# Attention products on quarters of the TensorE array, output and next scores issued together

**Trace summary.** One profiled execution on the slowest core, in us unless ns is written; L12 is line 12 of the kernel. 1 busy time (PEld: TensorE's weight loads), 2 busy tenths in 40 slices (PEclk: granted clock), 3 DMA queues, 4 the chain that ended last, 5 costly groups with the idle time before them and its releaser, 6 DMA issues.

```text
span 1524.1 us, 19417 instructions
## 1 busy us (share of the span) xinstructions
PE 1492.6 (98%) x7216; PEld 1197.5 (79%) x7216; DVE 875.3 (57%) x1452; ACT 522.2 (34%) x893; POOL 126.3 (8%) x118
## 2 busy tenths in 40 slices
PE   5989999999999999999999999999999999999999
PEld 4767777777787777877777777888888888888887
DVE  6887887887878778788787774221222122222211
ACT  3434444444444454544444442211112111112111
POOL 5552000000000000000000760000000000000000
PEclk9999999999999999999999999999999999999999
DMA  7331111111111120201100420011010101101000
GB/s 215 89 94 52 42 43 48 41 31 58 41 48 38 31 62 21 69 21 41 48 28 0 125 69 28 14 42 56 0 55 2 53 21 34 55 0 55 7 21 28
DMA packets 70877, 69.60 MB, mean 46 GB/s; under 512 B 41664, under 2 KB 41664, under 8 KB 70848
## 3 DMA queue, kind: packets, MB, share of 16 engines
q1 hardware_dynamic: 70848, 69.23, 14.9%
HBM read 51.38 MB, written 17.83 MB: 45 GB/s over the span
## 4 chain that ended last, share of the span: by engine, by line
PE 90%; DVE 7%; ACT 2%; issue 1%; DMA 1%; SPq 0%; DVEq 0%; ACTq 0%
PE bank L330 29%; PE bank L332 28%; PE bank L331 28%; PE bank L342 2%; PE bank L370 2%; DVE gsum L700 1%; DVE gsum L697 1%; DVE gsum L703 1%; DVE probs_t L655 1%; ACT g_hi L499 1%; DVE gsum L693 1%; ACT expo L519 1%; ACT expo L517 0%; ACT logs L522 0%; DMA k_sb<-k_dram 0%
## 5 line engine op out<-in xcount | busy, mean ns | idle before, releaser
L330 PE MATMUL bank<-x_hi,win_hi 128*128 128x512 f32 x1152 | 458.8, 398 | 11.7 <-DVE gsum L703 11.6
L332 PE MATMUL bank<-x_lo,win_hi 128*128 128x512 f32 x1152 | 450.8, 391 | 0.0
L331 PE MATMUL bank<-x_hi,win_lo 128*128 128x512 f32 x1152 | 450.2, 391 | 0.0
L330 PEld LDWEIGHTS bank<-x_hi,win_hi 128*128 128x128 f32 x1152 | 216.6, 188 | 71.1 <-DVE gsum L703 16.7
L332 PEld LDWEIGHTS bank<-x_lo,win_hi 128*128 128x128 f32 x1152 | 216.8, 188 | 47.3
L331 PEld LDWEIGHTS bank<-x_hi,win_lo 128*128 128x128 f32 x1152 | 216.9, 188 | 44.0
L330 PE MATMUL bank<-g_hi,wout_hi 128*128 128x512 f32 x576 | 227.5, 395 | 1.7 <-DVE g_lo L667 1.7
L332 PE MATMUL bank<-g_lo,wout_hi 128*128 128x512 f32 x576 | 227.2, 394 | 0.0
L331 PE MATMUL bank<-g_hi,wout_lo 128*128 128x512 f32 x576 | 227.0, 394 | 0.0
L499 ACT CAST g_hi<-gsum 128x512 fp32r<-128x512 f32 x144 | 89.3, 620 | 388.5 <-DVE gsum L703 343.8
L745 DVE TENSOR_TENSOR branch_max<-bank,first_branch 128x512 f32<-128x512 f32 x54 | 37.4, 692 | 298.3 <-PE bank L332 280.4
(11 more groups left out here) (76 smaller groups left out, 1396.8 us busy)
## 6 DMA issues: line engine op xcount, KB each, us to landing
q_sb<-q_dram SPq DMA_DIRECT2D x36, 256.0 KB, 2.9
k_sb<-k_dram SPq DMA_DIRECT2D x72, 128.0 KB, 3.5
v_sb<-v_dram SPq DMA_DIRECT2D x36, 256.0 KB, 2.7
out_dram<-stage SPq DMA_DIRECT2D x36, 256.0 KB, 2.0
y_scratch<-stage SPq DMA_DIRECT2D x32, 256.0 KB, 2.1
y_raw<-y_scratch SPq DMA_DIRECT2D x32, 256.0 KB, 3.1
raw<-w_out_dram SPq DMA_DIRECT2D x22, 256.0 KB, 2.9
raw<-w_max_dram SPq DMA_DIRECT2D x18, 256.0 KB, 2.6
```

The costliest lines, as they stand in the source:

```text
L330: pe.matmul(ps, w_hi, x_hi_, start=start, stop=False)
L331: pe.matmul(ps, w_lo, x_hi_, start=False, stop=False)
L332: return pe.matmul(ps, w_hi, x_lo_, start=False, stop=stop)
```

**Timings so far.**

| what | value |
|---|---|
| time, median of 3 runs | 1524.86 us (1524.83 to 1524.98) |
| span of the profiled execution | 1524.1 us |
| TensorE matmul busy, share of the span | 1492.6 us, 98% |
| VectorE busy | 875.3 us, 57% |
| ScalarE busy | 522.2 us, 34% |
| from 218 to 311 us (phase 1): TensorE, VectorE, ScalarE busy | 93.00, 75.42, 42.91 us |
| from 945 to 1520 us (phase 2): TensorE, VectorE, ScalarE busy | 575.00, 128.50, 100.54 us |
| first scores on TensorE: idle until VectorE's zeroing was done | 5.8 us |
| scores matmuls (L342): records, mean | 576, 294 ns |
| attention output matmuls (L370): records, mean | 576, 284 ns |
| TensorE idle for g_done (L330 behind VectorE's L703), whole kernel | 11.6 us |
| DMA packets under 512 bytes | 41664 of 70877 |

**Reference program.**

```python
# q, k, v: (8, 8, 576, 64); chunks of 64 tokens attend only within themselves
scores = scale * np.matmul(q_c, k_c.transpose(0, 1, 2, 4, 3))
scores = scores - np.max(scores, axis=-1, keepdims=True)
attn = np.exp(scores)
attn = attn / (np.sum(attn, axis=-1, keepdims=True) + 1e-09)
out = np.matmul(attn, v_c)                       # -> x, (4608, 512)
h = x @ w_in                                     # (512, 2048)
g = np.maximum(h, 0.0) + np.log1p(np.exp(-np.abs(h)))
x = g @ w_out                                    # (2048, 512)
h = np.maximum(np.maximum(x @ w1, x @ w2), x @ w3)   # each (512, 768)
return h @ w_out2                                # (768, 512)
```

**Modification.** k is loaded like q, without zeros, and the transposed probabilities are stored without zeros; the memsets go. Each 128x64 matmul with 128 columns becomes two 64x64 matmuls with 64 columns, on the array rows of its partitions. The two row halves write different PSUM banks of a pair: scores in the first half of each bank, the attention output in the second half. The output of block kt and the scores of block kt+1 (after the last block, those of block 0 of the tile after next) are issued one behind the other at steps 3, 7, 11 and 15; shift and normalise follow in the same step. x_next is copied once those scores are done, and VectorE's shift waits for that copy. TensorE's loop over the tiles is written out; the other engines keep theirs. Left out below: buffer shapes, lines where only `[:]` goes from a bank operand, and some context lines.

```diff
@@ -45,12 +45,10 @@
-    SCORE_AT = {0: 0, 4: 1, 7: 2, 10: 3}
-    NORM_AT = {1: 0, 5: 1, 8: 2, 11: 3}
-    TURN_AT = {2: (0, 0), 3: (0, 1), 6: (1, 0), 7: (1, 1), 9: (2, 0), 10: (2, 1), 12: (3, 0), 13: (3, 1)}
-    ATTEND_AT = {5: 0, 9: 1, 12: 2, 15: 3}
+    BURST_AT = {3: 0, 7: 1, 11: 2, 15: 3}
+    TURN_AT = {0: (0, 0), 1: (0, 1), 4: (1, 0), 5: (1, 1), 8: (2, 0), 9: (2, 1), 12: (3, 0), 13: (3, 1)}
     Y_SLOT = [0, 1, 2, 0]
-    assert FB == 16 and KT == 4 and MB * J == 18 and NT >= 3
+    assert FB == 16 and KT == 4 and MB * J == 18 and NT >= 4
...
@@ -108,13 +106,12 @@
-        banks = [ctx.enter_context(nc.psum_tensor(f"bank{i}", [P, TOK], F32)) for i in range(8)]
+        pairs = [ctx.enter_context(nc.psum_tensor(f"pair{i}", [P, 2, TOK], F32)) for i in range(4)]
+        banks = [pairs[i // 2][:, i % 2] for i in range(8)]
         y_ps, h_ps = banks[0:4], banks[4:6]
-        score_ps, turn_ps = banks[6], banks[7]
-        score_ps0 = [banks[6], banks[4], banks[5], banks[0]]
-        turn_ps0 = [banks[7], banks[1], banks[2], banks[3]]
-        probs_t0 = [probs_t[:], stage[:, 0:2].rearrange("p a (j n) -> p a j n", n=P)]
+        att_ps = pairs[3]
+        att_ps0 = [pairs[2], pairs[3], pairs[0], pairs[1]]
+        probs_t0 = [probs_t[:], stage[:, 0].rearrange("p (a j q) -> p a j q", a=2, q=D)]
         probs0 = [probs[:], expo[:, 0], expo[:, 1], gsum[:, 0]]
...
@@ -196,10 +192,16 @@
-            return ps[D * a:D * a + D, :].rearrange("p (j c q) -> p j c q", c=2, q=D)[:, :, c]
-        def probs_t_part(pt, a, c):
-            return pt[D * c:D * c + D, a, :, D * c:D * c + D]
+            return ps[D * a:D * a + D, 0].rearrange("p (j c q) -> p j c q", c=2, q=D)[:, :, c]
+        def scored(ps):
+            return ps[:, :, 0:TOK // 2].rearrange("p a (j k) -> p a j k", k=D)
+        def attended(ps):
+            return ps[:, :, TOK // 2:TOK].rearrange("p c (j q) -> p c j q", q=D)
+        def by_chunk(x):
+            return x.rearrange("p (j c q) -> p c j q", c=2, q=D)
@@ -210,10 +212,7 @@
                 sp.dma_start(q_sb[:, s], q[tile, kt]).then_inc(qk_loaded[s], 16)
-                for a in range(2):
-                    h = slice(D * a, D * a + D)
-                    src = k[tile, kt, h, :].rearrange("p (c j) -> p c j", j=D)
-                    sp.dma_start(k_sb[h, s, :, h], src).then_inc(qk_loaded[s], 16)
+                sp.dma_start(k_sb[:, s], k[tile, kt]).then_inc(qk_loaded[s], 16)
@@ -331,16 +330,18 @@
-            def scores(t, kt, ps, wait):
-                n, s = KT * t + kt, kt % 2
-                pe.wait_ge(qk_loaded[s], 48 * (2 * t + kt // 2 + 1))
-                if wait:
-                    pe.wait_ge(shifted, n)
-                for c in range(CH):
-                    mm = pe.matmul(ps[D * (c % 2):D * (c % 2) + D, P * (c // 2):P * (c // 2) + P],
-                                   q_sb[:, s, D * c:D * c + D], k_sb[:, s, c], start=True, stop=True)
+            def scores(t, kt, ps):
+                s = kt % 2
+                pe.wait_ge(qk_loaded[s], 32 * (2 * t + kt // 2 + 1))
+                for j in range(CH // 2):
+                        for c in range(2):
+                            h = slice(D * a, D * a + D)
+                            tok = slice(P * j + D * c, P * j + D * c + D)
+                            mm = pe.matmul(ps[D * c:D * c + D, a, D * j:D * j + D],
+                                           q_sb[h, s, tok], k_sb[h, s, tok], start=True, stop=True)
                 mm.then_inc(scores_ready, 1)
...
@@ -358,17 +359,17 @@
                     pe.wait_ge(probs_turned, 2 * (n - KT + 1))
-                    if kt:
-                        pe.wait_ge(x_staged, n - KT)
+                    pe.wait_ge(x_staged, n - KT)
                 else:
                 for j in range(CH // 2):
-                        h = slice(D * a, D * a + D)
-                        mm = pe.matmul(ps[h, P * j:P * j + P], v_sb[:, s, j, h], pt[:, a, j],
-                                       start=True, stop=True)
+                    for c in range(2):
+                        for a in range(2):
+                            h, b = slice(D * a, D * a + D), slice(D * c, D * c + D)
+                            at = slice(TOK // 2 + D * j, TOK // 2 + D * j + D)
+                            mm = pe.matmul(ps[h, c, at], v_sb[b, s, j, h], pt[b, a, j],
+                                           start=True, stop=True)
                 mm.then_inc(att_ready, 1)
...
@@ -394,16 +395,18 @@
                     w = slice(P * d, P * d + P)
                             g_hi[:, f % 2], g_lo[:, f % 2], f == 0, f == FB - 1).then_inc(y_step, 1)
-            def tile(t, first, last):
+            def tile(t, first, last, ahead):
                 for f in range(FB):
-                    if not last:
-                        if f in ATTEND_AT:
-                            attend(t + 1, ATTEND_AT[f], turn_ps, probs_t, False)
-                        if f in SCORE_AT:
-                            scores(t + 1, SCORE_AT[f], score_ps, True)
+                    if not last and f in BURST_AT:
+                        kt = BURST_AT[f]
+                        attend(t + 1, kt, att_ps, probs_t, False)
+                        if kt < KT - 1:
+                            scores(t + 1, kt + 1, att_ps)
+                        elif ahead:
+                            scores(t + 2, 0, att_ps)
                     hidden(t, f, first)
@@ -418,21 +421,23 @@
+                scores(0, kt, att_ps0[kt])
             pe.wait_ge(ident_made, 1)
-            pe.wait_ge(pairs_zeroed, 10)
-                scores(0, kt, score_ps0[kt], False)
             for kt in range(KT):
-                turn(kt, turn_ps0[kt], probs0[kt])
+                turn(kt, att_ps0[kt], probs0[kt])
                 if kt == 0:
-                    scores(0, KT - 1, score_ps0[KT - 1], False)
+                    scores(0, KT - 1, att_ps0[KT - 1])
                 else:
-                    attend(0, kt - 1, turn_ps0[kt - 1], probs_t0[(kt - 1) % 2], True)
-            attend(0, KT - 1, turn_ps0[KT - 1], probs_t0[(KT - 1) % 2], True)
-            tile(0, True, False)
-            with pe.Fori(1, NT - 1) as t:
-                tile(t, False, False)
-            tile(NT - 1, False, True)
+                    attend(0, kt - 1, att_ps0[kt - 1], probs_t0[(kt - 1) % 2], True)
+            attend(0, KT - 1, att_ps0[KT - 1], probs_t0[(KT - 1) % 2], True)
+            pe.wait_ge(x_split, 2)
+            scores(1, 0, att_ps)
+            tile(0, True, False, True)
+            for t in range(1, NT - 2):
+                tile(t, False, False, True)
+            tile(NT - 2, False, False, False)
+            tile(NT - 1, False, True, False)
...
@@ -512,19 +520,23 @@
                         round_g(t, f - 1, first)
+                    if not last and f in BURST_AT:
+                        stage_x(t + 1, BURST_AT[f], ahead)
                     act.wait_ge(h_ready, n + 1)
                     act.wait_ge(abs_done, n + 1)
                         .then_inc(logs_done, 1)
-                    if not last and f in SCORE_AT:
-                        exp_probs(t + 1, SCORE_AT[f], probs[:])
-                    if not last and f in ATTEND_AT:
-                        stage_x(t + 1, ATTEND_AT[f])
+                    if not last and f in BURST_AT:
+                        kt = BURST_AT[f]
+                        if kt < KT - 1:
+                            exp_probs(t + 1, kt + 1, probs[:])
+                        elif ahead:
+                            exp_probs(t + 2, 0, probs[:])
                 if not first:
@@ -534,28 +546,30 @@
                 act.wait_ge(att_ready, kt + 1)
-                nc.scalar.copy(x_hi[:, kt], turn_ps0[kt][:]).then_inc(x_hi_done, 1)
+                nc.scalar.copy(by_chunk(x_hi[:, kt]), attended(att_ps0[kt])).then_inc(x_hi_done, 1)
                     act.wait_ge(att_ready, kt - 1)
-                copy_turned(kt, turn_ps0[kt], probs_t0[kt % 2])
+                copy_turned(kt, att_ps0[kt], probs_t0[kt % 2])
                 if kt == 0:
             round_x0(KT - 1)
-            tile(0, True, False)
-            with act.Fori(1, NT - 1) as t:
-                tile(t, False, False)
-            tile(NT - 1, False, True)
+            exp_probs(1, 0, probs[:])
+            tile(0, True, False, True)
+            with act.Fori(1, NT - 2) as t:
+                tile(t, False, False, True)
+            tile(NT - 2, False, False, False)
+            tile(NT - 1, False, True, False)
             round_g(NT - 1, FB - 1, False)
                 act.wait_ge(y_step, KT * (FB * NT - 1) + d + 1)
...
@@ -597,33 +611,28 @@
-            for a in range(2):
-                nc.vector.memset(k_sb[D * a:D * a + D, :, :, D - D * a:P - D * a], 0.0)\
-                    .then_inc(pairs_zeroed, 1)
-            for pt in probs_t0:
-                for c in range(2):
-                        nc.vector.memset(pt[D * c:D * c + D, a, :, D - D * c:P - D * c], 0.0)\
```

(121 more changed lines are left out.)

3 lines of the change are left out of this document (1 added, 2 removed).

**Effect.** The edit saved 1.7% of the run time.

The changed kernel takes 1498.53 us (median of four runs, 1497.34 to 1499.88), against 1524.86 us before. The ratio is 0.9825, with a 95% interval of 0.9812 to 0.9837. The time lies inside the predicted range, but the gain is 26.3 us where 10 us were forecast.

A forecast was written before the change was run, and what follows sets the result against it. The prediction took TensorE to bound the kernel in the stage the change touches. Gains of 11, 5 and 2 us less 8 given back made 10 us less, 1515 us, 8 times in 10 between 1483 and 1576.

The forecast's parts named there:

- The pitch on the quarters: In merged bursts on TensorE: 25 ns a record, 64 records in 1.6 us instead of 1.74, 32 times, 5 us gained.
- The merging: A tile's eight attention bursts become four, each saving 0.35 us of emptying and refilling the array: 11 us over eight tiles.
- What was given back: At eight tile borders the normalise stands ahead of splitting x, so TensorE waits 1 us each: 8 us lost.
- The start: At the kernel's start the 5.8 us zeroing wait goes, mostly replaced by waiting for q and k: 2 us gained.
- Writing out the loop: TensorE's loop over the tiles: writing it out is worth nothing that the cited rows show.
- The way to slower: Weight load keeps a record's pitch at 54 ns; merged bursts 1.74 us longer, 56 us in all, 1573 us; slower 0.32.

**Why the forecast had the right sign and less than half the gain.**

The main cause of the 26 us is that the attention products run on four quarters of the array at the same time. A burst here is all attention products of one kind for one block of features, the scores or the attention output; a merged burst is one of each, back to back; each product is two records in the trace. A burst on quarters starts its 32 records within 0.51 us, 16 ns a record; in the kernel before it was 16 records of 128 columns, 54 ns apart. A single burst costs TensorE 0.82 us instead of 1.21, so a pair gains 0.79 us, and 32 pairs about 25 us. With the quarters kept and every merged burst split again, the kernel took 1508.7 us, 17.0 us less than the kernel before on the same chip. That it is the quarters working together and not merely shorter or cheaper records is shown by the order: with the same records issued one quarter after the other a merged burst took 2.61 us instead of 1.09 and the kernel 1543.6 us; with two quarters in turn 1.50 us and 1508.9 us. A record held its quarter for 58 ns in all three.

**The pitch on the quarters: the step that failed.** The prediction's sum was 11 us for merging the bursts, 5 for the quarters and 2 at the start, less 8 given back at the tile borders: 10 us. For the quarters it took 25 ns for a record, so that the 64 records of a merged burst would take 1.6 us instead of 1.74, worth 5 us over 32 bursts. With its 0.35 us for emptying and refilling, a merged burst would have cost 1.95 us. It cost 1.28 us: 0.67 us less, 32 times, 21 us. The prediction had named the case ("if all four quarters stream at once it is less") and then given it almost nothing. The rows of before would have sized it: 16 records of 128 columns in 0.87 us on two column halves mean that a record held its half for 109 ns; an estimate from that, half the time for half the columns, is 54 ns for a quarter, and with four at once 14 ns a record. With the measured 1.28 us in its place the sum of 10 us would have been 31, against 26.3 measured. Most of the rest was lost in the first tile (below).

The Trainium skill, "TensorE: Matmul & The Clock Gate", section "Wait — 56ns, not 53.3ns?", says that start-to-start never drops below about 25 ns however few the columns. Here it is 16 ns across quarters, so the measurement decides against that figure for records on different quarters. "TensorEngine Tiling (Array Packing)" of the Trainium skill, section "Key Properties", says that tiles of the array load weights and multiply independently; this case's trace agrees, with 16 ns in turn against 41 ns one quarter after the other.

**The merging was right.** The prediction took 0.35 us for emptying and refilling the array around a burst, and 11 us for merging. With quarters kept and the pair split again, the pair cost 1.63 us instead of 1.28, and the kernel 1508.7 us, 10.2 us more. The reading behind the 0.35 us was right by luck. The prediction took a burst behind a burst for 0.87 us from the chain of waits, where a piece starts only when the one before it has ended (31.25). In the timeline that burst starts at 31.08 and the next wide matmul at 32.05, so it takes 0.97 us. But its records start in pairs every 109 ns, and 16 of them so take 0.87 us. That the 0.35 us are emptying and refilling is an interpretation; the runs show what a border costs, not why.

**What was given back was right.** The prediction said that the normalise ahead of the splitting of x would make TensorE wait 1 us at each of eight borders, 8 us. It waits 1.11 us at a steady border, 2.75 us at the first, and 9.4 us in seven waits; there are seven such borders and not eight, since the last tile but one has no tile after next. Its reason was only half of it: with the normalise behind the splitting that wait went to 1.0 us, but the next one, for g_lo, grew from 2.2 to 8.1 us, and the kernel gained 5.0 us.

**The start was mis-sized, and the difference was lost in the first tile.** The prediction gave 2 us for the zeroing that goes, with most of the 5.8 us wait replaced by one for q and k. That wait did grow, by 5.0 us, but the first wide matmul starts at 27.67 us in the kernel after and at 32.05 us before, 4.4 us earlier. What makes up the 4.4 us was not separated. By the start of the second tile the lead is still only 4.1 us (139.57 against 143.69), although that tile too has four merged bursts, 4.6 us by the steady tiles' count. In it TensorE waits for VectorE's gsum and g_lo for 11.1 us up to 125 us (8.6 before), and then 2.75 us for x_lo at the border. The granted clock, of the levels 1.2 and 2.4 GHz, was at the lower one for parts of the first tile (mean 0.57 from 40 to 45 us, after 5 us in which TensorE was busy for 0.62; before 0.66, after 2.79), and again behind that border (mean 0.67 from 140 to 145 us, after 5 us in which it was busy for 2.25; before 1.00, after 5.00). Twelve wide matmuls into the second tile the lead is down to 2.6 us (144.00 against 146.56). From there each steady tile adds 3.3 us.

**Writing out the loop is worth nothing, as predicted.** Done alone in the kernel before, it gave a ratio of 1.0 (0.999 to 1.0009).

**The way to slower did not come.** The prediction priced 1573 us for records that keep a pitch of 54 ns whatever their columns, set by the weight load. The pitch of the weight loads fell with that of the matmuls, to 16 ns. The price itself does not follow from the prediction's terms either: without the 5 us for the quarters and with 56 us more, they give 1524.86 - 11 - 2 + 8 + 56 = 1576 us.

**What to carry to other kernels.**

Small float32 products that fill half of the array's rows with zeros and leave half of its columns unused are worth cutting to quarters, and the issue order should go round the quarters (here each row half wrote its own PSUM bank; one bank for both was not tried): the same records cost 1.09, 1.50 or 2.61 us by their order alone. On a kernel bound by TensorE, put such bursts together where they interrupt a stream of wide matmuls (0.35 us each here; in all 10 of the 26 us), but look first at what the engine that feeds them then does at its busiest point. Joining three pairs in the kernel before saved 0.33 us each and made the kernel 0.4% slower, since with its new step tables TensorE waited longer for VectorE. To size a gain from quarters, take from the trace how long one record holds its part of the array, and divide by the parts at work; the mean pitch alone hides it.

**What the runs showed that had not been expected.**

- The records of two bursts, and of neighbouring runs on different quarters, need not start in the order of issue: with the products issued one quarter after the other, the first scores record started at 410.60, ahead of the last attention output records at 410.65, 410.71 and 410.77, although it was issued behind them.
- On one quarter, 64-column float32 records follow each other every 58 ns, whether one, two or four quarters are at work. Across four quarters they start every 16 ns over the first 32 of a burst, and just under 15 ns, a quarter of 58, after the first four.
- The cost of a border between wide fp32r matmuls and a burst, 0.33 to 0.35 us, is the same for padded products of 128 columns and for quarters of 64.
- The wait of the changed kernel at the first tile border cost more than its 2.75 us. The granted clock was lower behind it, and eight wide matmuls started 0.40 to 0.43 us apart instead of 0.23.
